# Two orders changed in a routed mixture-of-experts kernel: the load of the next chunk's x, and two fills that GpSimd issues

## The chip, the cores and the metric

One NeuronCore of a Trainium2 chip. The time is the device time of one execution in microseconds (us). Three executions of the kernel before gave 1005.88, 1010.77 and 1010.95 us.

## The reference

Three layers in a row, all in float32, on 2304 tokens of 512 features:

```python
# 1. decayed attention: 4 batches x 8 heads, 576 positions, 64 features
scores = q @ k.T / sqrt(64)
x = ((scores * gamma[h] ** (i - j)) [i >= j]) @ v          # no softmax
# 2. gated layer, 1536 wide
x = (sigmoid(x @ w_gate) * (x @ w_val)) @ w_out
# 3. mixture of 8 experts, 1024 wide, the best two per token
noisy = x @ r_gate + log1p(exp(x @ r_noise)) * noise
weights = softmax over the two largest of noisy
out[token] += weight * (relu(x[token] @ w1[e]) @ w2[e])
```

## The kernel before, in words

Every float32 operand of a matmul is held as a rounded half (hi) and the rest (lo), and each product is three matmuls (hi·hi, hi·lo, lo·hi), issued by `mm3` (L572 to L575).

The program has three stages. In attention, 16 units (batch and pair of heads) leave x, turned, in DRAM (`xT_scratch`); batch 0's first 384 tokens stay on the chip. The gated layer then runs in six chunks of 384 tokens (`NCH` = 6, `CH` = 384), numbered 0 to 5, and the router picks each token's experts a chunk later. In the last stage each of the eight experts in turn reads its rows and adds its products to the result.

In the gated layer a chunk has 12 blocks of 128 features (`FB`). For each block f TensorE computes gate and val, ScalarE the sigmoid, VectorE the product `h_raw` (`mlp`, L1292), and the two share hi and lo of h. After the 12 blocks the output projection makes three tiles of y, one for each 128 tokens, which ScalarE copies to `yt`. TensorE may be two blocks ahead of VectorE's product: `val(f)` waits on `h_ready` for block f-2 (L724).

The weights of blocks 0 to 3 stay on the chip. Those of blocks 4 to 11 go through a ring of four places (`RING_W`). Blocks 4 to 7 of the next chunk, 1 MB each, are asked for by SP when blocks 8 to 11 of this chunk have been computed, and blocks 8 to 11 when 4 to 7 have been (L484 to L491). The next chunk's x (`load_x`, 768 KB, rows of 1536 bytes) stands in the same queue behind the first four. It lands where the lo half of x lies, so it can be asked for only when the last `val` of the chunk before is over; ScalarE rounds it to hi (`x_round`, L896), VectorE takes the rest (`x_rest`, L1171).

ScalarE's order at the end of a chunk is: copy of y tile 0, `x_round` of the next chunk, copy of tile 1, copy of tile 2 (`output`, L976). VectorE's order is: `x_rest`, 16 logit columns of y tile 0, 16 of tile 1, and in the next chunk 5 columns of tile 2 before block 0's product (`mlp`, L1299 to L1304 and L1289). Each column is one multiply-and-sum over 512 features.

GpSimd (POOL) writes with its own DMA queue (q0). `scatter(c)` sends a chunk's rows of y to the lists of the experts in `rows_scratch`, in six indirect DMAs of 128 rows, when the router has the slots (`slot_ready`), one chunk later. Ahead of the first scatter the first 384 rows of every list have been filled with pad rows by ScalarE's queue. The pads of rows 384 to 640 of every list (8 DMAs of 516 KB) are issued by POOL behind `scatter(0)`, and behind those the clearing of the result (one DMA of 4864 KB from a tile of zeros). `scatter(1)` waits for the pads, the first addition to the result for the clearing. SP's DMAs are in the queue q1.

The loops: SP's `Fori(0, NCH - 2)` with index i serves the loads for chunk i + 2 while chunk i + 1 runs. POOL's `Fori(1, NCH - 1)` scatters chunks 1 to 4. Names like "chunk 2's x" mean the x that chunk 2 computes with, which is asked for at the end of chunk 1's blocks.

Of the kernel before, what the change touches and what calls it, by code (L numbers as in the profile page):

```python
# [20 lines left out]
E, FE = 8, 1024  # L21
# [6 lines left out]
NCH = N // CH  # L28
# [15 lines left out]
HELD = 4  # L44
RING_W = 4
# [41 lines left out]
def program(nc, qT, kT, kn, vn, vt, w_gate, w_val, w_out, r_gate, r_noise, noise, w1, w2,  # L87
            decay, q_decay, k_decay, tail_decay, consts, pads, out):
    with ExitStack() as ctx:
# [5 lines left out]
        def sem(name):  # L95
            return ctx.enter_context(nc.semaphore(name))
# [89 lines left out]
        c = Region(144 * KIB, 16 * KIB)  # L186
# [11 lines left out]
        c = Region(160 * KIB, 36 * KIB)  # L198
# [39 lines left out]
        rest_filled = sem("rest_filled")  # L238
        wo_in = [sem(f"wo_in{i}") for i in range(4)]
        x_dma = sem("x_dma")  # L240
# [159 lines left out]
        def _(sp):  # L400
# [29 lines left out]
            def stream(f):  # L430
                sp.dma_start(wb_sb[:, FB - RING_W - 3 + f % RING_W, :, :, :].bitcast(F32).rearrange("p a k c -> p (a k c)"),
                             w_split[f - HELD]).then_inc(streamed[f % RING_W], 16)
# [29 lines left out]
            def load_x(c):  # L462
                sp.dma_start(x_raw[:, :, :], xT[:, :, bass.ds(c * CH, CH)].rearrange("k p t -> p k t")
                             ).then_inc(x_dma, 16)
# [19 lines left out]
            with sp.Fori(0, NCH - 2) as i:  # L484
                for f in range(HELD, HELD + RING_W):
                    sp.wait_ge(val_ready, FB * i + FB + f + RING_W + 1)
                    stream(f)
                load_x(i + 2)
                for f in range(HELD + RING_W, FB):
                    sp.wait_ge(val_ready, FB * i + 2 * FB + f - RING_W + 1)  # L490
                    stream(f)  # L491
# [79 lines left out]
        def _(pe):  # L571
# [229 lines left out]
            def down(e, t):  # L801
                n = TE * e + t
                _, _, hh, hl, o = half(t)
                p = rows_of(t)
                if n >= 2:
                    pe.wait_ge(yc_copied, n - 1)
                else:
                    pe.wait_ge(y_copied, TJ * NCH)
                for k in range(EB):
                    if t in (0, 3):  # L810
                        pe.wait_ge(ht_lo_ready, 2 * EB * e + (0 if t < 3 else EB) + k + 1)
                    if t == 0 and k % 2 == 0:
                        pe.wait_ge(w2_lo_ready, 4 * e + k // 2 + 1)
                    mm = mm3(YC[n % 2][0:p, :], hh[:, k, o:o + p], hl[:, k, o:o + p], w2_hi[:, k, :], w2_lo[:, k, :],
                             k == 0, k == EB - 1)
                mm.then_inc(yc_ready, 1)
# [61 lines left out]
        def _(act):  # L878
# [130 lines left out]
            def xt_round(e, t):  # L1009
                n = TE * e + t  # L1010
                hi, _, _, _, o = half(t)
                act.wait_ge(xt_ready, n + 1)
                if e:
                    act.wait_ge(hid_ready, 2 * EB * (e - 1) + (EB if t < 3 else 2 * EB))
                act.copy(by_token(hi[:, :, o:o + P]), by_feature(turned(t))).then_inc(xt_hi_ready, 1)
# [117 lines left out]
        def _(dve):  # L1133
# [189 lines left out]
            def xt_rest(e, t):  # L1323
                n = TE * e + t
                hi, lo, _, _, o = half(t)
                dve.wait_ge(xt_hi_ready, n + 1)
                tt(by_token(lo[:, :, o:o + P]), by_feature(turned(t)), by_token(hi[:, :, o:o + P].bitcast(F32)),
                   ALU.subtract).then_inc(xt_lo_ready, 1)
# [198 lines left out]
        def _(pool):  # L1527
# [47 lines left out]
            def scatter(c):  # L1575
                pool.wait_ge(slot_ready, c + 1)
                pool.sem_inc(passed_by["gpsimd"], 1)
                for j in range(TJ):
                    for k in range(2):
                        pool.indirect_dma_start(  # L1580
                            rows, bass.IndirectOffsetOnAxis(ap=slot_i[:, k, j:j + 1], axis=0), yt[:, j, :], None,
                        ).then_inc(scattered[2 * j + k], 16)

            for e in range(E):
                pool.wait_ge(prefilled[e], 16)
            scatter(0)
            for e in range(E):
                pool.dma_start(rows[e * REGION + CH:e * REGION + FULL, :].rearrange("(n p) c -> p n c", p=P),
                               pads.rearrange("p (a c) -> p a c", a=1).to_broadcast([P, TE - TJ, ROW])
                               ).then_inc(rest_filled, 16)  # L1590
            pool.dma_start(out.rearrange("(p n) (c d) -> p (n c) d", p=P, d=P),
                           zeros[:, :].rearrange("p (a d) -> p a d", a=1).to_broadcast([P, OUT_ROWS // P * KB, P])
                           ).then_inc(zeroed, 16)
            pool.wait_ge(rest_filled, 16 * E)
            with pool.Fori(1, NCH - 1) as c:
                scatter(c)
            scatter(NCH - 1)

# [67 lines left out]
```

## Time and profile before

| | us |
|---|---|
| runs, median (lowest, highest) | 1010.77 (1005.88, 1010.95) |
| the profiled execution | 1008.25 |
| its span, first to last instruction | 1006.3 |
| TensorE (PE) busy | 968.3 |
| VectorE (DVE) busy | 505.6 |
| ScalarE (ACT) busy | 327.3 |
| GpSimd (POOL) busy | 180.4 |
| mean granted clock of TensorE | 0.993 of full speed |

The span has attention up to about 112 us (with the first chunk of the gated layer begun beside it), the gated layer up to about 556 us and the experts up to the end. The chunks 1 to 5 of the gated layer take between 75 and 89 us each. Times of single instructions are given in us from the span's start. An engine's idle time matters only where TensorE ends up waiting for it. A DMA's time runs from its issue to its landing, which includes whatever stands before it in its queue. A time below is that of the profiled execution.

### The profile page before, as it was taken

The page shows a single profiled execution, that of the slowest core. Times are in us where ns is not written, and L with a number is a line of the kernel's source. Part 1 is how long each engine was busy: PE and PEld are TensorE (multiplying, and loading weights), DVE is VectorE, ACT ScalarE, POOL GpSimd, SP SyncE. Part 2 cuts the span into 40 slices and gives each one's busy share as a digit, 9 for nine tenths or more (in the row PEclk, how much of TensorE's full clock was granted, in tenths as well). Part 3 has the DMA queues.
Part 4 walks back from the last instruction along what each step waited for, and adds up shares of the span by engine and source line. Part 5 has one row for each costly group of instructions (what it writes and reads, how often), then busy time and mean ns, then how long its engine had stood idle before and what let it go on. Part 6 is the DMA issues. An engine that isn't in the chain of part 4 may idle for free.

```text
span 1006.3 us, 15628 instructions
## 1 busy us (share of the span) xinstructions
PE 968.3 (96%) x6004; PEld 892.5 (89%) x6004; DVE 505.6 (50%) x1332; ACT 327.3 (33%) x561; POOL 180.4 (18%) x162
## 2 busy tenths in 40 slices
PE   6999999997799899999999999999999999999996
PEld 5899989986798898998998989989898989898994
DVE  4455331417735836836835556727272644536320
ACT  1332432511431331341343434424243433333320
POOL 3774400140020020020020321120102011111102
PEclk9999999999899999999999999999999999999999
DMA  9999790299182173173158188264644646351403
GB/s 326 326 329 354 249 379 1 104 393 299 60 282 88 40 260 128 37 261 129 37 194 282 49 154 236 48 209 105 179 91 121 151 115 157 105 135 22 115 11 41
DMA packets 88895, 166.14 MB, mean 165 GB/s; under 512 B 13104, under 2 KB 50224, under 8 KB 82432
## 3 DMA queue, kind: packets, MB, share of 16 engines
q1 hardware_dynamic: 70816, 124.76, 38.1%
q0 software_dynamic: 10896, 28.95, 11.9%
q10 hardware_dynamic: 7120, 11.57, 3.2%
q8 instruction: 42, 0.69, 0.3%
q14 instruction: 21, 0.17, 0.1%
HBM read 128.19 MB, written 49.75 MB: 177 GB/s over the span
## 4 chain that ended last, share of the span: by engine, by line
PE 80%; DMA 7%; issue 6%; DVE 5%; ACT 1%; SPq 0%; POOLq 0%; DVEq 0%; POOL 0%
PE bank L573 25%; PE bank L574 24%; PE bank L575 24%; DMA x_raw<-xT_scratch 5%; DVE yT L1187 2%; PE bank L635 1%; DVE bank L1187 1%; DVE lg L1187 1%; PE bank L624 1%; PE bank L586 1%; DMA qk_in<-kT 1%; DMA result<-y_out,idx 1%; PE bank L609 1%; ACT x_hi L898 1%; DMA kv_in<-vn 1%
## 5 line engine op out<-in xcount | busy, mean ns | idle before, releaser
L573 PE MATMUL bank<-x_hi,wb_sb 128*128 128x384 f32 x432 | 145.4, 336 | 0.0
L575 PE MATMUL bank<-x_hi,wb_sb 128*128 128x384 f32 x432 | 144.4, 334 | 0.0
L574 PE MATMUL bank<-x_lo,wb_sb 128*128 128x384 f32 x432 | 144.3, 334 | 0.0
L1604 POOL DMA_INDIRECT result<-y_out,idx x40 | 64.6, 1614 | 356.7 <-ACT y_out L1032 230.5
L1580 POOL DMA_INDIRECT rows_scratch<-yt,slot_i x36 | 39.5, 1096 | 401.8 <-DVE slot_i L1261 283.0
L1135 DVE TENSOR_TENSOR h_raw<-bank,sig 128x384 f32<-128x384 f32 x64 | 35.7, 558 | 126.2 <-PE bank L575 123.6
L573 PE MATMUL bank<-xa_hi,w_hi 128*128 128x384 f32 x256 | 85.8, 335 | 0.0
L575 PE MATMUL bank<-xa_hi,w_lo 128*128 128x384 f32 x256 | 85.6, 334 | 0.0
L574 PE MATMUL bank<-xa_lo,w_hi 128*128 128x384 f32 x256 | 85.6, 334 | 0.0
L573 PE MATMUL bank<-wo_hi,h_hi 128*128 128x512 f32 x216 | 85.0, 394 | 0.0
L575 PE MATMUL bank<-wo_hi,h_lo 128*128 128x512 f32 x216 | 84.2, 390 | 0.0
L574 PE MATMUL bank<-wo_lo,h_hi 128*128 128x512 f32 x216 | 84.1, 390 | 0.0
L573 PEld LDWEIGHTS bank<-x_hi,wb_sb 128*128 128x128 f32 x432 | 81.1, 188 | 0.0
L574 PEld LDWEIGHTS bank<-x_lo,wb_sb 128*128 128x128 f32 x432 | 81.1, 188 | 0.0
L575 PEld LDWEIGHTS bank<-x_hi,wb_sb 128*128 128x128 f32 x432 | 81.1, 188 | 0.0
L575 PE MATMUL bank<-w_hi,ha_lo 128*128 128x512 f32 x192 | 74.9, 390 | 0.0
L574 PE MATMUL bank<-w_lo,ha_hi 128*128 128x512 f32 x192 | 74.8, 390 | 0.0
L573 PE MATMUL bank<-w_hi,ha_hi 128*128 128x512 f32 x192 | 74.8, 390 | 0.0
L1346 DVE SCALAR_TENSOR_TENSOR ha_lo<-bank,ha_hi 128x384 fp32r<-128x384 f32 x64 | 35.6, 557 | 77.5 <-ACT ha_hi L1023 77.3
L1032 ACT ACTIVATE y_out<-bank,wtab 128x512 f32<-128x512 f32 (+1 forms) x40 | 27.6, 690 | 142.0 <-PE bank L575 142.0
L573 PE MATMUL bank<-xb_hi,w_hi 128*128 128x240 f32 x256 | 70.4, 275 | 0.0
L574 PE MATMUL bank<-xb_lo,w_hi 128*128 128x240 f32 x256 | 70.3, 275 | 0.0
(171 smaller groups left out, 2138.5 us busy)
## 6 DMA issues: line engine op xcount, KB each, us to landing
wb_sb<-w_split SPq DMA_DIRECT2D x32, 1024.0 KB, 5.0
w_in<-w SPq DMA_DIRECT2D x8, 2048.0 KB, 9.7
w_raw<-w SPq DMA_DIRECT2D x32, 512.0 KB, 7.3
w_split<-wb_sb SPq DMA_DIRECT2D x8, 1024.0 KB, 16.1
rows_scratch<-pads ACTq DMA_DIRECT2D x8, 774.0 KB, 6.7
xa_in<-rows_scratch SPq DMA_DIRECT2D x32, 192.0 KB, 6.5
result<-zeros POOLq DMA_DIRECT2D x1, 4864.0 KB, 40.9
qk_in<-qT SPq DMA_DIRECT2D x16, 288.0 KB, 4.9
```

Of the source, the lines that this page charges most:

```text
L573: pe.matmul(o, a_hi, b_hi, start=first, stop=False)
L574: pe.matmul(o, a_hi, b_lo, start=False, stop=False)
L575: return pe.matmul(o, a_lo, b_hi, start=False, stop=last)
L586: return pe.matmul(SCORE[h][:, t], k[:, t], q[:, t], start=True, stop=True)
L609: mm = pe.matmul(STATE[rows_, o:o + DH], kv_in[r][:, c, rows_], kv_in[r][:, NBLK + c, rows_], start=True, stop=True)
L624: pe.matmul(ATTN[rows_, t], kv_in[r][:, NBLK + c, rows_], probs[i][h][:, t], start=(c == 0), stop=False, skip_group_check=True)
L1032: act.activation(y_out[n % 3][0:p, :], bank[4 + n % 2][0:p, :], ACT.Copy, scale=wtab[0:p, n:n + 1]).then_inc(yc_copied, 1)
L1135: return dve.tensor_tensor(o, a, b, op)
L1187: dve.tensor_tensor_reduce(spent, yt[:, j, 0:D], wr_all[:, e, :], 1.0, 0.0, ALU.mult, ALU.add, lg[:, j, e:e + 1]).then_inc(logit_step, 1)
L1346: dve.scalar_tensor_tensor(out=lo[:, f, 0:width], in0=HID[n % 4][:, 0:width], scalar=0.0, in1=hi[:, f, 0:width].bitcast(F32), op0=ALU.max, ...
L1580: pool.indirect_dma_start(rows, bass.IndirectOffsetOnAxis(ap=slot_i[:, k, j:j + 1], axis=0), yt[:, j, :], None,).then_inc(scattered[2 * j ...
L1604: pool.indirect_dma_start(out, bass.IndirectOffsetOnAxis(ap=idx[0:p, n:n + 1], axis=0), y_out[n % 3][0:p, :], None, compute_op=ALU.add,).t ...
```

## The change

It changes two orders and adds one wait.

- SP asks for the next chunk's x as soon as the wait for the last `val` is over, ahead of block 7's weights, where it did so behind them.
- POOL waits, behind `scatter(0)`, until chunk 2's x has landed (`x_dma` at 32: chunk 1's x and chunk 2's), and then issues the eight pads.
- POOL waits for the pads and runs `scatter(1)`, and only then issues the clearing of the result; the loop begins with `scatter(2)`.

```diff
             with sp.Fori(0, NCH - 2) as i:
                 for f in range(HELD, HELD + RING_W):
                     sp.wait_ge(val_ready, FB * i + FB + f + RING_W + 1)
+                    if f == HELD + RING_W - 1:
+                        load_x(i + 2)
                     stream(f)
-                load_x(i + 2)
                 for f in range(HELD + RING_W, FB):
...
             scatter(0)
+            pool.wait_ge(x_dma, 32)
             for e in range(E):
                 pool.dma_start(rows[e * REGION + CH:e * REGION + FULL, :].rearrange("(n p) c -> p n c", p=P),
                                pads.rearrange("p (a c) -> p a c", a=1).to_broadcast([P, TE - TJ, ROW])
                                ).then_inc(rest_filled, 16)
+            pool.wait_ge(rest_filled, 16 * E)
+            scatter(1)
             pool.dma_start(out.rearrange("(p n) (c d) -> p (n c) d", p=P, d=P),
                            zeros[:, :].rearrange("p (a d) -> p a d", a=1).to_broadcast([P, OUT_ROWS // P * KB, P])
                            ).then_inc(zeroed, 16)
-            pool.wait_ge(rest_filled, 16 * E)
-            with pool.Fori(1, NCH - 1) as c:
+            with pool.Fori(2, NCH - 1) as c:
                 scatter(c)
             scatter(NCH - 1)
```

## Rows read from the trace of the kernel before

**Rows 1.** The page's first part: busy us, share of the span, instructions of TensorE.
```profile
PE 968.3 (96%) x6004; PEld 892.5 (89%) x6004; DVE 505.6 (50%) x1332; ACT 327.3 (33%) x561; POOL 180.4 (18%) x162
```

**Rows 2.** Waits of TensorE (us, times, longest): whole span, then chunks 3, 4 and 5.
```profile
PE bank L573 <- DVE h_raw L1135: 16.2, 4, 12.2
...
PE bank L573 <- DVE h_raw L1135: 3.1, 1, 3.1
...
PE bank L573 <- DVE h_raw L1135: 0.6, 1, 0.6
...
PE bank L573 <- DVE h_raw L1135: 0.2, 1, 0.2
```

**Rows 3.** Stretches of chunk 2: length, PE, PEld, DVE, ACT, POOL busy, clock, DMA, GB/s.
```profile
257.60:261.00 3.40, 3.30 (x10) 3.30 (x11) 3.40 (x12) 1.31 (x3) 0.00 (x0) 0.51 0.00 0
270.00:280.00 10.00, 10.00 (x60) 10.00 (x59) 6.13 (x29) 8.86 (x13) 0.00 (x0) 1.00 0.69 229
```

**Rows 4.** Timeline of ScalarE (start us, us, instruction), the ends of chunks 1 and 2.
```profile
218.81 0.59 ACT L918 COPY yt<-bank 128x512 f32<-128x512 f32 x1 [7.10 <-PE bank L575]
231.24 1.48 ACT L898 CAST x_hi<-x_raw 128x1536 fp32r<-128x1536 f32 x1 [11.84 <-DMA x_raw<-xT_scratch]
...
307.67 0.59 ACT L918 COPY yt<-bank 128x512 f32<-128x512 f32 x1 [7.03 <-PE bank L575]
311.02 1.48 ACT L898 CAST x_hi<-x_raw 128x1536 fp32r<-128x1536 f32 x1 [2.76 <-DMA x_raw<-xT_scratch]
```

**Rows 5.** Timeline of SP's queue: block 6 and x, then blocks 6, 7 and x.
```profile
206.36 0.32 SPq L431 DMA_DIRECT2D wb_sb<-w_split  x1
...
211.04 0.41 SPq L463 DMA_DIRECT2D x_raw<-xT_scratch  x1
...
295.30 0.32 SPq L431 DMA_DIRECT2D wb_sb<-w_split  x1
...
299.46 0.32 SPq L431 DMA_DIRECT2D wb_sb<-w_split  x1
299.98 0.56 SPq L463 DMA_DIRECT2D x_raw<-xT_scratch  x1
```

**Rows 6.** Us to landing: blocks issued at 206.36, 295.30, 299.46, 453.54; then x's five.
```profile
wb_sb<-w_split SPq DMA_DIRECT2D x1, 1024.0 KB, 12.7
...
wb_sb<-w_split SPq DMA_DIRECT2D x1, 1024.0 KB, 8.8
...
wb_sb<-w_split SPq DMA_DIRECT2D x1, 1024.0 KB, 8.1
...
wb_sb<-w_split SPq DMA_DIRECT2D x1, 1024.0 KB, 6.7
...
DMA to landing us min/median/max: 8.2/11.0/20.2
```

**Rows 7.** Timeline of POOL: the pads, the clearing, the last DMA of scatter 1.
```profile
204.26 5.56 POOL L1588 DMA_DIRECT2D rows_scratch<-pads  x8
209.80 3.21 POOL L1591 DMA_DIRECT2D result<-zeros  x1
...
296.04 1.21 POOL L1580 DMA_INDIRECT rows_scratch<-yt,slot_i  x1 [0.30 <-issue]
```

**Rows 8.** Queues (packets, MB, share): 289:312, 201:217, 221:229 (two), 304:306, 237:249.
```profile
q0 software_dynamic: 480, 1.59, 17.7%
...
q0 software_dynamic: 479, 1.59, 24.5%
...
q0 software_dynamic: 505, 1.87, 68.3%
q1 hardware_dynamic: 507, 0.78, 34.4%
...
q1 hardware_dynamic: 283, 0.74, 92.7%
...
q0 software_dynamic: 889, 3.62, 98.0%
```

## The prediction, made before the changed kernel was run

> **What bounds the kernel now.** The page's first part is read first: TensorE is busy 96% of the span [rows 1], so only its gaps can be won, and a transfer counts only where TensorE ends up waiting for it. The waits of TensorE come next: all that matter in the six chunks are four waits for one VectorE product (h_raw), 16.2 us in all, the longest 12.2; chunk 3 has 3.1 of it, chunk 4 0.6, chunk 5 0.2, so the 12.2 is chunk 2's [rows 2]. The first 10 matmuls behind the long wait take 3.4 us at a granted clock of 0.51 (1.2 GHz, but for the last), where at 1.00 (2.4 GHz) 60 take 10 us and 10 so 1.7 [rows 3]; TensorE had stood idle before them: the wait costs 12.2 + 1.6 = 13.8 us.
>
> Why is VectorE late? In its order the x of the next chunk comes first (x_rest), then 37 logit columns, then the product. x_rest waits for ScalarE's rounding of x, and that for the transfer. ScalarE has copied the first third of y at 218.81 and rounds x only at 231.24, as it lands: 12.43 us between the two starts, and a wait of 12.2. In chunk 3 the two starts are 3.35 apart (307.67, 311.02) and the wait is 3.1 [rows 2, 4]. So TensorE's wait is x's landing, less the start of the y copy, less 0.2 us; where x is in time 0.2 us is left, as in chunk 5. x has to land by about 219.2 for chunk 2 and 308.1 for chunk 3.
>
> Chunk 2's x is issued at 211.04 and takes 20.2 us, chunk 3's at 299.98 and takes 11.0 [rows 5, 6]. The packets of the DMA queues tell what stood in its way. One scatter of six DMAs is 480 packets of POOL's queue (q0). From 201 to 217 q0 moved 479: that is scatter 0 alone, and the pads, issued 204.26 to 209.82, stood behind it [rows 7, 8]. So the pads did not delay the streamed block f=6 (issued 206.36, landed 12.7 later at 219.06 [rows 5, 6]); what did is SP's queue itself, with the 4 MB of wr_all, and the scatter. From 221 to 229, when x is moving, q0 moved 505 packets (pads) and SP's q1 507 [rows 8]: the queues take turns, packet for packet. q1's were 1.5 KB, q0's 3.7.
>
> **The change part by part.** All sums are against the profiled execution's own 1008.25 us (span 1006.3, 1.95 around it).
>
> *x ahead of the last streamed block.* Two issues of SP change places: x goes 0.5 us earlier, and 1 MB no longer stands before it in q1. The block (f=7) goes 0.4 us later and lands some us later; TensorE reads it only at the eighth block of the next chunk, and at 257.6 it is at the third of chunk 2 [rows 3], so some 40 us hide that. x can't go sooner, since it overwrites what TensorE reads until the wait before it is over.
>
> Chunk 2. x now follows f=6. How far behind the block ahead does x land when little else moves? In chunk 3 the block lands at 299.46 + 8.1 = 307.56 and x at 310.98, 3.4 later; in chunk 5, where x takes the least, 8.2 + 0.52 - 6.7 = 2.0 later [rows 5, 6]. With the pads behind x and the scatter's packets out by 217, I take 2.7: 219.06 + 2.7 = 221.8, a wait of 221.8 - 218.8 - 0.2 = 2.8 us. A wait of 3.1 in chunk 3 costs no clock that the waits show, so I book none. Saved: 13.8 - 2.8 = 11.0. Bounds: x lands with f=6, which leaves 0.2 (saved 13.6); or x starts only when f=6's packets are out (some 2 us before its landing), needs 528 packets at 283 in 2 us [rows 8], 3.7 us, and 2 us to report: 222.9, a wait of 3.9 (saved 9.9).
>
> *Pads behind chunk 2's x.* POOL waits for x (221.8) and then issues the eight pads in 5.6 us. Queued behind the wait on POOL are the pads and scatter 1, whose rows are needed at 289.6 - 11 at the earliest [rows 7]. The pads are 4.2 MB; q0 moved 1.87 MB in 8 us beside x [rows 8], so 18 us and the issue put them at about 246, 32 us before scatter 1. Cost nothing; without that cover scatter 1 would slip, and with it the y copies of chunk 2 that wait for its first two DMAs.
>
> *Clearing of the result behind scatter 1.* POOL issues it right behind scatter 1's last DMA (296.04 + 1.21), 3.2 us [rows 7], with nothing to do until scatter 2 some 70 us later. But its 4.98 MB now meet chunk 3's x, asked for at 299.46. That is the price. f=6 lands at 295.30 + 8.8 = 304.1 [rows 5, 6], so x's packets start at about 302.3; scatter 1's are mostly out a microsecond later, and then the zeros take every other turn. A zeros packet holds an engine 212 ns (889 in 12 us on 16 engines, 98%), one of x 105 ns (283 in 2 us, 92.7%) [rows 8]. x has 33 packets for each engine; some 7 go first, 26 x 0.317 = 8.2 us for the rest: 303.3 + 8.2 and 1.8 to report, 313.3. Wait: 313.3 - 307.7 - 0.2 = 5.4 us, where it was 3.1: lost 2.3. Bounds: the zeros come too late to bite and x lands 2.0 behind f=6, at 306.1, in time (won 2.9); or they take turns from the first packet (33 x 0.317 = 10.5, landing at 314.8, a wait of 6.9) and the clock falls as in chunk 2, 1.6 more (lost 5.4). I take the middle one, nearest to what pads did to x.
>
> The Trainium skill, "DMA: Bandwidth & Descriptors", section "Queues, rings and completion order", has each DMA engine go round its queues a packet at a time, with some 9 to 17 descriptors in a typical packet. The trace agrees with the turns, but x's packets are 1.5 KB, one run of a row each [rows 8]. By the page's size x would give way only four times on each engine, under 1 us by the zeros packet above, and the sum would be that of the first rival.
>
> Chunk 4: no zeros are left by then (they need 16 to 35 us), and x without 1 MB ahead is in time: 0.6 to 0.2, saved 0.4. Chunk 5: 0.2 stays.
>
> Sum: 11.0 + 0.4 - 2.3 = 9.1 us less: 999.2 for the profiled execution. The three runs shown go from 1005.88 to 1010.95 with the median at 1010.77; on that it would be 1001.7. I take the middle base, 1009.5, and forecast **1000.4**. The bounds of both chunks give it a range of its own of 997.8 (saved 13.6) to 1004.6 (saved 9.9, lost 5.4).
>
> **The rivals.**
> 1. *The zeros don't bite in chunk 3.* They are ready too late, or x gets more per turn: 11.0 + 0.4 + 2.9 = 14.3 less, 995.2; with chunk 2's x in time too 16.9 less, 992.6. For it: the zeros stand behind scatter 1 in q0. Against it: q0 has few scatter packets left when x starts, and the one-to-one turns.
> 2. *x gains no place.* If f=7's packets run beside x's though issued later, x lands some 2.6 us later in both chunks than I have it: 9.1 - 5.2 = 3.9 less, and 1.6 of clock: 1007.2. Against it: in all chunks x landed behind the block issued before it.
> 3. *The stall moves to chunk 3.* The zeros get two packets for one of x: 26 x (0.105 + 0.424) = 13.8, x lands at 319, a wait of 11.1 and 1.6 of clock, 9.6 lost: 1.8 less, 1007.7. For it: chunk 2's x needed 20.2 us beside this traffic. Against it: 505 to 507.
> 4. *Slower: POOL's queue goes first.* x waits in chunk 3 until the zeros are out: some 1220 packets x 212 ns over 16 engines, 16.3 us; 303.3 + 16.3, 2.7 for x's rest and 1.8: 324.1, a wait of 16.2 and 1.6 of clock, 14.7 lost: 3.3 more than before, 1012.8. It decides from the point where chunk 3 loses more than the 11.4 won elsewhere: x landing past 320.8. For it: the zeros are issued 2 us ahead of x. Against it again the turns.
>
> **How the numbers follow.** Forecast 0.62, rival 1 0.18, rival 2 0.06, rival 3 0.09, rival 4 0.05. 0.5% is 5 us, about what a measurement of this kernel can tell from no change. Faster by more: the forecast and rival 1 but for a corner with both upper bounds, and a little of rival 2: 0.80. Same: 0.16, rivals 2 and 3, most of 4 and that corner. Slower by more: 0.04, rival 4 with x later than worked out. The range reaches to rival 1's best and to rival 2: 992.5 to 1007.0, which leaves out most of rivals 3 and 4.
>
> **What would show it.** Right: TensorE's wait for h_raw in chunk 2 at 2 to 4 us with no matmuls at half clock behind it; x there issued ahead of the last block and landing 2 to 3.5 us behind f=6; pads issued after it; in chunk 3 q0 moving zeros packets at x's rate while x moves, and a wait of 4 to 7 us there. Wrong: chunk 3's x in time; or a wait over 10 us in chunk 3; or f=6 of chunk 2 landing clearly before 219, which would mean that the pads had held up SP's queue after all.

## The result, and the profile after

The changed kernel took 997.38 us (median of 4 runs, 996.54 to 1000.53) against 1010.86 for the kernel before on the same chip (4 runs, 1005.88 to 1011.77): a ratio of 0.9882, 95% interval 0.9843 to 0.9922. Timed again beside other kernels it had 0.9878 (0.9841 to 0.9915). The forecast was 1000.4, the range 992.5 to 1007.0. The profiled execution of after took 996.65 us, 11.6 less than that of before. One execution of the kernel before, beside the first four experiments, took 1747.5 us at a mean granted clock of 0.74 and is left out of every comparison.

The waits of TensorE after (us, times, longest), the whole span and then chunks 2, 3, 4 and 5, answer to [rows 2]. The lines of the code have moved: h_raw's L1135 is now L1136.

```profile
PE bank L574 <- DVE h_raw L1136: 4.3, 4, 2.0
...
PE bank L574 <- DVE h_raw L1136: 2.0, 1, 2.0
...
PE bank L574 <- DVE h_raw L1136: 1.8, 1, 1.8
...
PE bank L574 <- DVE h_raw L1136: 0.2, 1, 0.2
...
PE bank L574 <- DVE h_raw L1136: 0.2, 1, 0.2
```

16.2 us of waiting became 4.3. ScalarE's timeline (start, length, instruction) at the ends of chunks 1, 2 and 3 gives the accounts; it answers to [rows 4].

```profile
219.49 0.59 ACT L919 COPY yt<-bank 128x512 f32<-128x512 f32 x1 [7.11 <-PE bank L576]
221.66 1.48 ACT L899 CAST x_hi<-x_raw 128x1536 fp32r<-128x1536 f32 x1 [1.58 <-DMA x_raw<-xT_scratch]
...
296.60 0.59 ACT L919 COPY yt<-bank 128x512 f32<-128x512 f32 x1 [7.03 <-PE bank L576]
298.67 1.48 ACT L899 CAST x_hi<-x_raw 128x1536 fp32r<-128x1536 f32 x1 [1.49 <-DMA x_raw<-xT_scratch]
...
375.20 0.59 ACT L919 COPY yt<-bank 128x512 f32<-128x512 f32 x1 [7.03 <-PE bank L576]
```

From one first y copy to the next a chunk takes: chunk 2 88.86 us before (307.67 - 218.81) and 77.11 after; chunk 3 78.30 and 78.60; chunk 4 75.78 and 75.42. The part ahead of chunk 2 came out 0.7 longer in this execution, the part behind chunk 4 0.5 shorter. So 11.75 us came from chunk 2, and chunk 3 gave nothing, though its wait fell from 3.1 to 1.8. The stretch right behind that wait tells why (length, busy times, granted clock); the second line is that behind chunk 3's wait of 3.1 before the change, the third that behind chunk 2's wait after it:

```profile
326.00:329.00 3.00, 3.00 (x11) 3.00 (x10) 3.00 (x11) 0.54 (x2) 0.00 (x0) 0.50 0.00 0
...
341.00:345.00 4.00, 4.00 (x25) 4.00 (x24) 4.00 (x12) 1.00 (x2) 0.00 (x0) 1.00 0.00 0
...
250.00:253.00 3.00, 3.00 (x19) 3.00 (x18) 3.00 (x9) 0.93 (x2) 0.00 (x0) 1.00 0.02 5
```

TensorE runs at half clock (1.2 GHz) for some 3 us there, 11 matmuls where full clock does 18 [rows 3]. With the edges of that stretch it costs about 1.6 us, as the last experiment shows; behind the longer 3.1 of before the clock had stayed full.

SP's queue and POOL's, and the landings of block 6 and of x in chunks 2 and 3 (last column), answer to [rows 5 to 7]:

```profile
207.05 0.32 SPq L431 DMA_DIRECT2D wb_sb<-w_split  x1
211.36 0.41 SPq L463 DMA_DIRECT2D x_raw<-xT_scratch  x1
...
284.23 0.32 SPq L431 DMA_DIRECT2D wb_sb<-w_split  x1
288.53 0.39 SPq L463 DMA_DIRECT2D x_raw<-xT_scratch  x1
```
```profile
221.93 5.54 POOL L1590 DMA_DIRECT2D rows_scratch<-pads  x8 [16.97 <-DMA x_raw<-xT_scratch]
...
286.17 3.20 POOL L1595 DMA_DIRECT2D result<-zeros  x1
```
```profile
wb_sb<-w_split SPq DMA_DIRECT2D x1, 1024.0 KB, 12.5
...
x_raw<-xT_scratch SPq DMA_DIRECT2D x1, 768.0 KB, 10.3
...
wb_sb<-w_split SPq DMA_DIRECT2D x1, 1024.0 KB, 7.6
...
x_raw<-xT_scratch SPq DMA_DIRECT2D x1, 768.0 KB, 10.1
```

Chunk 2's block 6 still takes 12.5 us (12.7 before), with no pads in any queue: the pads had not held it up. x lands 2.1 behind it. Chunk 3's block 6 lands at 284.23 + 7.6 = 291.8 and x 6.8 us behind it: there the clearing does bite, but less than forecast.

### The profile page after: what moved, and what is told of

The parts are those of the page before. It is cut to its first block, busy times and chain, and to the rows that moved or that the text cites. A ratio compares the mean times of both kernels' runs of the same rounds, so it can differ in the third digit from the quotient of the medians.

```text
span 994.7 us, 15625 instructions
## 1 busy us (share of the span) xinstructions
PE 969.8 (97%) x6004; PEld 893.9 (90%) x6004; DVE 505.6 (51%) x1332; ACT 327.4 (33%) x561; POOL 180.7 (18%) x162
## 4 chain that ended last, share of the span: by engine, by line
PE 80%; issue 6%; DVE 5%; DMA 5%; SPq 1%; POOL 1%; ACT 1%; POOLq 0%; DVEq 0%; ACTq 0%
PE bank L574 25%; PE bank L575 24%; PE bank L576 24%; DMA x_raw<-xT_scratch 2%; DVE yT L1188 2%; PE bank L636 1%; DVE bank L1188 1%; PE bank L625 1%; DVE lg L1188 1%; DMA kv_in<-vn 1%; PE bank L587 1%; DMA result<-y_out,idx 1%; PE bank L610 1%; POOL rows_scratch L1581 1%; ACT x_hi L899 1%
## 5 line engine op out<-in xcount | busy, mean ns | idle before, releaser
L1136 DVE TENSOR_TENSOR h_raw<-bank,sig 128x384 f32<-128x384 f32 x64 | 35.5, 555 | 126.4 <-PE bank L576 123.7
```

What stands on the lines that cost most here:

```text
L1136: return dve.tensor_tensor(o, a, b, op)
```

## The experiments

Two things were open. Are both parts of the change needed? And is the rest, 2.0 and 1.8 us, what the prediction named: the blocks ahead of x in chunk 2, the clearing beside x in chunk 3? The first four kernels shared one chip (before: 1010.28, the median of 12 runs), the last three another (1008.83).

### x's place alone

```diff
             scatter(0)
-            pool.wait_ge(x_dma, 32)
...
-            pool.wait_ge(rest_filled, 16 * E)
-            scatter(1)
             pool.dma_start(out.rearrange(...), zeros...)
-            with pool.Fori(2, NCH - 1) as c:
+            pool.wait_ge(rest_filled, 16 * E)
+            with pool.Fori(1, NCH - 1) as c:
```

> Only SP's part of the change: x ahead of block 7, pads and clearing issued as before, behind scatter 0. Theory (the two DMA queues take turns packet for packet, and both parts of the change are needed): chunk 2's x starts behind block 6, meets the pads, needs 33 packets x 0.26 us on each engine, 8.6 us, and lands some 10 us behind block 6: TensorE's wait there about 9 us (before 12.2, changed kernel 2.0). Chunk 3 has no clearing beside its x, which lands 2 to 3.4 us behind block 6: wait 0.2 to 0.5. In all about 6 to 7 us less than before, near 1002. Rival (SP's order alone does it, pads do not matter): chunk 2's wait 2 to 3 us, a time like that of the changed kernel or a little under it, 994 to 997.

Measured: 1001.9 us, ratio 0.9919 (0.9895 to 0.9943). TensorE's wait in chunk 2, and the packets of both queues from 217 to 221 and from 221 to 225:

```profile
PE bank L574 <- DVE h_raw L1136: 9.9, 1, 9.9
```
```profile
q0 software_dynamic: 281, 1.01, 65.8%
q1 hardware_dynamic: 274, 0.54, 35.0%
...
q0 software_dynamic: 243, 0.89, 71.1%
q1 hardware_dynamic: 239, 0.36, 34.9%
```

From 221 on SP's packets are x's own 1.5 KB (0.36 MB in 239). x takes turns with the pads, one to one, and the wait is 9.9 where about 9 was expected. The other three waits are 0.2 each: without the clearing beside it chunk 3's x is in time.

### GpSimd's part alone

```diff
-                    if f == HELD + RING_W - 1:
-                        load_x(i + 2)
                     stream(f)
+                load_x(i + 2)
```

> Only GpSimd's part: pads behind chunk 2's x, clearing behind scatter 1, x asked for behind block 7 as before. Theory: chunk 2's x stands behind block 7 (2.6 us more than in the changed kernel): wait 4.5 to 5.5 us. Chunk 3's x stands behind block 7 too, which itself meets the clearing: wait 4 to 7 us (before 3.1, changed 1.8). Chunk 4's as before, 0.6. In all 4 to 9 us less than before. Rival (the pads held nothing up, the order in SP's queue is all): chunk 2's wait stays at 10 us or more, and the time is that of before or worse.

Measured: 1007.16 us, ratio 0.9979 (0.9962 to 0.9996): 3.1 us less by the medians, 0.4 to 3.8 by the interval. Waits in chunks 2 and 3, the packets of 297 to 303 as chunk 3's x moves, and a stretch behind chunk 2's wait:

```profile
PE bank L573 <- DVE h_raw L1135: 4.4, 1, 4.4
...
PE bank L573 <- DVE h_raw L1135: 8.4, 1, 8.4
```
```profile
q0 software_dynamic: 404, 1.65, 70.9%
q1 hardware_dynamic: 397, 0.67, 30.4%
```
```profile
250.00:253.00 3.00, 3.00 (x11) 3.00 (x11) 3.00 (x11) 0.99 (x3) 0.00 (x0) 0.50 0.00 0
```

Chunk 2's wait came close to the 4.5 to 5.5 expected, 4.4. Chunk 3's 8.4 is over the 4 to 7 expected: x, behind block 7, meets the clearing in full, 404 packets against 397. TensorE ran at half clock behind both waits, where before it did so behind chunk 2's alone, so the gain is smaller than the 4 to 9 us of the theory. So the clearing behind scatter 1 is a real price, and x's earlier place is what kept it small. By the medians the parts alone save 8.4 and 3.1 us, both together 13.5; the runs of before scatter over nearly 6 us, and by the ratios it is about 8, 2 and 12. TensorE's four waits say it without that scatter: 16.2 us before, 10.6 and 13.6 with one part, 4.3 with both.

### x ahead of all four streamed blocks

```diff
-                for f in range(HELD, HELD + RING_W):
-                    sp.wait_ge(val_ready, FB * i + FB + f + RING_W + 1)
-                    if f == HELD + RING_W - 1:
-                        load_x(i + 2)
-                    stream(f)
+                sp.wait_ge(val_ready, FB * i + 2 * FB)
+                load_x(i + 2)
+                for f in range(HELD, HELD + RING_W):
+                    stream(f)
```

> The changed kernel, with x asked for ahead of all four streamed blocks (4 to 7), which are issued right behind it, up to 13 us later than before. Theory (what is left of chunk 2's wait is blocks 4 to 6, held up by the 4 MB of wr_all, ahead of x in SP's queue): chunk 2's x lands 5 to 7 us after its issue instead of 10.3, in time, wait 0.2; chunk 3's x lands ahead of block 4, 5 to 8 us after its issue, wait 0.2 to 0.5. The blocks land 15 to 20 us behind x, TensorE needs them 40 us behind it, no wait. 3 to 5 us under the changed kernel (the upper end if the half clock behind chunk 3's wait goes too): 991.5 to 994. Rival (x is slow by itself, its short rows and the scatter's packets): waits of 1.5 us and more stay in chunks 2 and 3, time within 1 us of the changed kernel.

Measured: 990.81 us, ratio 0.9811 (0.9788 to 0.9835). Waits of TensorE in the whole span, the landing of chunk 2's x (last column; issued at 211.31), and SP's packets from 211 to 213:

```profile
PE bank L573 <- DVE h_raw L1135: 1.0, 4, 0.3
```
```profile
x_raw<-xT_scratch SPq DMA_DIRECT2D x1, 768.0 KB, 5.5
...
q1 hardware_dynamic: 38, 0.06, 29.0%
```

Chunk 2's x lands 5.5 us after its issue where it took 10.3, no wait is over 0.3, and the blocks, now up to 13 us later, are missed by nobody. What was left of chunk 2's wait were the blocks ahead of x. That these were slow for the 4 MB of wr_all ahead of them was not tried by itself.

### x ahead of all four, GpSimd as before

The edit on SP is that of the experiment above, the one on GpSimd that of the first experiment:

```diff
+                sp.wait_ge(val_ready, FB * i + 2 * FB)
+                load_x(i + 2)
...
-            pool.wait_ge(x_dma, 32)
```

> x ahead of all four streamed blocks, GpSimd's DMAs as before the change (pads and clearing behind scatter 0). Theory: scatter 0's packets keep GpSimd's queue until 217, so chunk 2's x, alone ahead in SP's queue, lands by about 217 before pads get a turn: wait 0.2 to 1, chunk 3 0.2. A time like that of the kernel with x first and GpSimd's part changed, 991.5 to 995: then GpSimd's part is needed only because blocks stand ahead of x. Rival (pads always take half the turns from x): chunk 2's wait 4 us or more, 996 and up.

Measured: 999.65 us, ratio 0.9897 (0.9873 to 0.9921): here the theory fell, and what the rival named came, a wait of over 4 us and 996 and up. Chunk 2's wait, and the packets from 211 to 215 and from 217 to 223; x was issued at 211.23:

```profile
PE bank L573 <- DVE h_raw L1135: 6.7, 1, 6.7
```
```profile
q0 software_dynamic: 304, 1.09, 101.3%
...
q0 software_dynamic: 408, 1.50, 71.5%
q1 hardware_dynamic: 414, 0.64, 30.9%
```

Two things went against it. With no blocks in SP's queue the scatter was through sooner (its last DMA took 11.2 us to land, 15.2 in the kernel before), so the pads were there before x. And x did not get its turns at once: in the first four microseconds the pads filled the engines and not one packet of x moved; then the turns were even. In the experiment above, where GpSimd's queue had little left to move from 211 to 213 (20 packets), x's first packets moved within 2 us. So it stays necessary that the pads wait for x, even with the best place in SP's queue: 999.65 with the old order on GpSimd, 990.81 with the new one.

### The clearing behind chunk 3's x

```diff
             pool.wait_ge(rest_filled, 16 * E)
             scatter(1)
+            pool.wait_ge(x_dma, 48)
             pool.dma_start(out.rearrange(...), zeros...)
```

> The changed kernel, with the clearing of the result issued only when chunk 3's x has landed too. Theory (chunk 3's wait of 1.8 us in the changed kernel is the clearing: it takes turns with the last packets of x): x there lands 6 to 7.5 us after its issue instead of 10.1, wait 0.2 to 0.5; 1.6 us less, and 1.5 more in a run in which the half clock followed that wait; 993.5 to 995.5 where the changed kernel has 996.7. Rival (the wait is the scatter's packets and block 6 ahead of x, the clearing comes too late to bite): the wait stays at 1.5 to 2 us, the time that of the changed kernel. Chunk 2's wait of 2.0 us stays in both.

Measured: 992.96 us, ratio 0.9842 (0.9821 to 0.9863), 2.0 under the changed kernel on the same chip (994.98), a little better than expected. The intervals of the two ratios overlap, so the waits carry the argument. Waits in chunks 2 and 3, and the landing of chunk 3's x (10.1 us in the changed kernel):

```profile
PE bank L574 <- DVE h_raw L1136: 2.0, 1, 2.0
...
PE bank L574 <- DVE h_raw L1136: 0.2, 1, 0.2
```
```profile
x_raw<-xT_scratch SPq DMA_DIRECT2D x1, 768.0 KB, 7.0
```

Chunk 3's wait was the clearing. The same profile shows when the clearing moves with nothing else about: POOL's issue, and the packets of 298 to 299, the first of its queue since.

```profile
295.09 3.16 POOL L1596 DMA_DIRECT2D result<-zeros  x1 [9.62 <-DMA x_raw<-xT_scratch]
...
q0 software_dynamic: 7, 0.03, 8.4%
```

### The clearing right behind the pads

```diff
             for e in range(E):
                 pool.dma_start(rows[e * REGION + CH: ...], pads...)
+            pool.dma_start(out.rearrange(...), zeros...)
             pool.wait_ge(rest_filled, 16 * E)
             scatter(1)
-            pool.dma_start(out.rearrange(...), zeros...)
```

> The changed kernel, with the clearing issued right behind the pads (both behind chunk 2's x) and ahead of scatter 1: of GpSimd's part only the wait for x is left. Theory: pads and clearing move between 222 and 255 us, when SP's queue has only block 7 of chunk 3's place to bring, and meet no x: chunk 2's wait 2.0 as in the changed kernel, chunk 3's 0.2 to 0.5, time 993.5 to 995.5. So the clearing's place behind scatter 1 costs 1.6 us and more and wins nothing. Rival (the clearing still holds up scatter 1 or the blocks of chunk 2, asked for from 258 us): a new wait in chunk 2 or a later scatter 1, time at or over that of the changed kernel.

Measured: 994.12 us, ratio 0.9849 (0.9828 to 0.9870). Chunk 3's wait is 0.2 as expected, chunk 2's 1.9. The clearing's own move behind scatter 1 was not needed once it stood behind chunk 2's x. It is 1.2 us over the kernel above, within the intervals of both, and in the profiled executions the stretch behind chunk 2's wait has that, at a clock of 0.66 on the mean:

```profile
248.00:252.00 4.00, 4.00 (x18) 4.00 (x17) 4.00 (x13) 0.52 (x1) 0.00 (x0) 0.66 0.99 280
```

### The changed kernel again

> The changed kernel itself once more, to be compared with the other two on one chip. Both theories: waits of some 2 us in chunks 2 and 3. If the half clock behind the short wait of chunk 3 hangs on where the wait falls and not on its length, it need not be there again: 996 to 998 with it, 994.5 to 996.5 without.

Measured: 994.98 us (994.27 to 1001.0). Waits of 1.9 and 1.8 in chunks 2 and 3, and no half clock behind either in the profiled execution:

```profile
325.00:329.00 4.00, 4.00 (x25) 4.00 (x24) 4.00 (x13) 0.99 (x3) 0.00 (x0) 1.00 0.00 0
```

From y copy to y copy chunk 3 takes 76.97 us here and 78.60 in the first profile of this kernel. The 1.6 us are the clock's, at the same length of wait.

## Why the prediction was right, and where a size was off

**The relation.** x's landing less the y copy less 0.2 gives 221.66 - 219.49 - 0.2 = 2.0 and 298.67 - 296.60 - 0.2 = 1.9; measured 2.0 and 1.8.

**Chunk 2.** Forecast: x at 221.8, a wait of 2.8, 11.0 us saved. Measured: x at 221.7, a wait of 2.0 (TensorE itself reached this point 0.7 later), no half clock, 11.75 saved. The agreement of the landing is in part luck: block 6 landed 0.5 later than before (219.55 against 219.06), and x 2.1 behind it where 2.7 was taken. The full clock was luck too: behind a wait of 1.9 at this place the kernel with the clearing right behind the pads ran at half clock. Its reasons held: the pads stood behind scatter 0, and block 6, at 219.6 with the pads out of the way, was no sooner. x ahead of the blocks took that wait away.

**The pads** were issued at 221.93 and cost nothing, as booked; x's order alone left a wait of 9.9.

**Chunk 3: the term that was mis-sized.** The forecast gave the clearing 26 of the 33 turns of x on each engine, 8.2 us: a wait of 5.4, 2.3 lost. Measured was a wait of 1.8. The turns themselves are right, as 404 to 397 showed. The Trainium skill ("DMA: Bandwidth & Descriptors", section "Queues, rings and completion order") has them so as well. The size of a packet in the Trainium skill, which the prediction set against x alone, would lengthen the clearing's turns too, so by it the clearing would not have come cheaper. A turn here is one of the trace's packets: with GpSimd's part alone the two queues' counts differ by at most 4 in each quarter of a microsecond from 298 to 303, over 16 engines. What was wrong is how much of x was through when the turns began, and how long a turn is. The packets of 290 to 294, 292 to 293 and 294 to 296 in the changed kernel:

```profile
q1 hardware_dynamic: 511, 0.91, 68.4%
q0 software_dynamic: 155, 0.53, 33.9%
...
q1 hardware_dynamic: 203, 0.30, 86.3%
q0 software_dynamic: 12, 0.05, 11.9%
...
q1 hardware_dynamic: 95, 0.49, 60.2%
q0 software_dynamic: 84, 0.34, 43.0%
```

By their sizes (1536 bytes and 4096) the trace tells the packets of x and of the clearing apart. x's first starts at 290.50, the clearing's first at 292.67, and by then 351 of x's 512 packets have started, on the mean 22 of 32 on each engine, where the forecast let 7 go first; by 294 it is 462, and from there on the turns are about even, 84 to 95. Two reasons are in the rows. x began sooner: block 6 took 7.6 us and not 8.8. And the clearing began later: issued at 286.17, it takes POOL 3.2 us, and where nothing else moves (the kernel in which it waits for x) its first packet came 0.6 us after the end of its issue, almost 4 us after it began. Here, beside x, it came 3.3 us after the end. The forecast had let it start as the scatter's packets ran out, a microsecond behind x's first.

The turns are shorter, too: 404 and 397 packets in 6 us on 16 engines make 0.24 us for one of each, where the forecast had 0.317. It had read the 283 packets of 304 to 306 as x's, 105 ns each; they hold 0.74 MB, 2.6 KB on the mean, since 49 of them are block 7's of 8 KB. A packet of x took 65 ns there. And from x's last packet (297.96) to its landing (298.63) it was 0.7 us, not the 1.8 of the sum. What lies against this is x's tail: its last 50 packets took from 294 to 297.96, longer than the ten turns left. Before the change, with no clearing about, x's last 58 packets there took from 308 to 310.5 as well; why is open. x behind block 7 met the clearing in full, and TensorE waited 8.4.

**The clock.** The forecast booked none behind waits of 3 to 5 us, since 3.1 had cost none. It cost 1.6 behind a wait of 1.8, more than the 1.3 by which the wait fell. So chunk 3 lost 0.3 of the forecast's 2.3, by another way.

**Chunk 4** gave 0.36 of the 0.4 booked. The sum was 9.1, the profiled executions differ by 11.6: 2.0 of the rest is chunk 3, 0.75 chunk 2, and 0.2 went the other way outside these chunks. By the prediction's own signs chunk 2 came as told, at the edge (a wait of 2.0 where 2 to 4 was named, x 2.1 behind block 6), and chunk 3 did not: a wait of 4 to 7 was named.

**The rivals.** The first (the clearing doesn't bite) was half right in the size: 11.6 us less is midway between the forecast's 9.1 and its 14.3. But with the clearing held back x lands 3.1 us sooner after its issue and the time is another 2.0 us less, so it does bite. That x gains no place is out (x landed 2.1 behind block 6, and its order alone came to 1001.9). The stall did not move to chunk 3, though GpSimd's part alone shows it on its way there (8.4). POOL's queue does not go first; it only kept the engines for some four microseconds where it was there first (211 to 215).

## What to carry to other kernels

In this kernel a transfer that the compute waits for is best asked for ahead of everything in its queue that is needed later, even where that makes the others late: x ahead of all four blocks came to 0.9811 of before, x ahead of one to 0.9882 and 0.9878, some 7 us. Bulk fills on another queue are held until it has landed, since here they took half the turns and filled the engines where they were first, and it was enough to hold them by a wait on its semaphore. The lowest time measured is that of the change with x ahead of all four blocks, 990.81 us; its interval (0.9788 to 0.9835) overlaps that of the clearing behind chunk 3's x (0.9821 to 0.9863), and the two together were not tried.

## What the runs showed of the hardware that was not expected

- A queue that joins engines which another queue keeps full got its first packets late: x none in the four microseconds from 211 to 215 beside the pads (issued 211.23, first packet 215.42), and then 414 to 408. With little else moving x's first packet came 1.1 us after its issue (211.31, 212.38). The clearing beside x looked the same: 3.3 us from the end of its issue to its first packet, against 0.6 with nothing else about. Why is open.
- The half clock does not go by the length of the wait alone. Behind the five longest waits (4.4, 6.7, 8.4, 9.9 and 12.2 us) TensorE ran at 1.2 GHz. Behind waits of 1.8 and 1.9 us it ran at 1.2 GHz for 3 us in two profiles; behind 1.8, 1.9, 2.0 and 3.1 in others it stayed at 2.4. So a wait of 2 us may cost 3.6, and runs of one kernel differ by the clock: the changed kernel took 994.27 us at a mean clock of 0.997 and 1001.0 at 0.990. What decides was not tried.
